# Attention and two gated products on one core: one tile in three normalised on GpSimd, first weights split earlier, products with v reordered

### What is the reference?

```python
scores = scale * np.matmul(q, k.transpose(0, 1, 3, 2))        # q, k, v: 4 x 8 heads x 576 x 64, float32
thresh = np.max(scores, axis=-1, keepdims=True) - tau
scores = np.where(scores >= thresh, scores, -1000000000.0)
attn = np.exp(scores - np.max(scores, axis=-1, keepdims=True))
attn = attn / (np.sum(attn, axis=-1, keepdims=True) + 1e-09)
x = np.matmul(attn, v)                                         # -> 2304 tokens x 512
...
h = x @ w_in;  x = (h * np.clip(h + 3.0, 0.0, 6.0) / 6.0) @ w_out      # 512 -> 2048 -> 512
h = x @ w2_in; y = (np.maximum(h, 0.0) ** 2) @ w2_out                  # 512 -> 2048 -> 512
```

### What does the change do?

Tiles 2, 5, 8, ... of the first block (`POOL_TILES`, eight of them) are normalised by a GpSimd instruction that multiplies by `rinv` and adds `flat`, at the head of GpSimd's tick, with a semaphore of their own; the others stay on ScalarE. The first three weight units are split in ticks 4, 7 and 10 and no longer all in tick 23. `unit_start` runs in ticks 23, 25 and 28 instead of 25, 26 and 28, and ahead of `keep_busy`, which now ends before tick 23. In the lead the high part of q is made one tick earlier, and the order within a tick changes on ScalarE, GpSimd and VectorE; in the slots ScalarE does `upper_prob` before `upper_q`. `times_v` makes all products with `p_hi` first and waits for `p_lo` only after them.

```diff
--- before.py
+++ after.py
@@ -61,6 +61,7 @@
...
 HEADS = 2 * len(JOBS)
+POOL_TILES = [t for t in range(len(TILES)) if JOBS[TILES[t].job].block == 0 and t % 3 == 2]
 assert max(job.length + job.length % P for job in JOBS) <= SPAN
@@ -76,7 +77,8 @@
...
 TICKS = LEAD + len(BLOCKS) * SLOTS + 1
-START_TICKS = [HEAD_TILES + ahead for ahead in (1, 2, 4)]
+FIRST_UNITS = [4 + 3 * unit for unit in range(3)]
+START_TICKS = [HEAD_TILES + ahead for ahead in (-1, 1, 4)]
 BUSY_SLOTS = 58
@@ -138,7 +140,7 @@
...
         CHUNK.append(max(ADD[final] + (0 if n == 0 else 1), LEAD + (n - 1) * SLOTS + 25 if n else 0))
-SPLIT_Q = [-1 if h < 2 else SCORE[FINAL_TILE[h - 2]] + choose(FINAL_TILE[h-2], 2, 0) for h in range(HEADS)]
+SPLIT_Q = [-1 if h < 2 else SCORE[FINAL_TILE[h - 2]] + choose(FINAL_TILE[h-2], 1, 0) for h in range(HEADS)]
 SPLIT_K = [-1 if h < 2 else SCORE[FINAL_TILE[h - 2]] + choose(FINAL_TILE[h-2], 1, 0) for h in range(HEADS)]
...
+        pool_prob_ready = sem("pool_prob_ready")
@@ -291,6 +294,13 @@
         turned = turned_banks[:].rearrange("p b c -> p (b c)")[:, 512 - P:1024]
+
+        def wait_normal(engine, t):
+
+            if t in POOL_TILES:
+                engine.wait_ge(pool_prob_ready, POOL_TILES.index(t) + 1)
+            else:
+                engine.wait_ge(prob_ready, t + 1 - sum(p < t for p in POOL_TILES))
...
@@ -424,9 +434,16 @@
...
                 if t >= PROBS:
-                    pool.wait_ge(prob_ready, t - PROBS + 1)
+                    wait_normal(pool, t - PROBS)
                 nc.gpsimd.tensor_scalar(flat[:, i:i + 1], above[:, i:i + 1], 0.0, 1.0 / (S + 1e-9), ALU.is_gt,
                                         ALU.mult).then_inc(flat_ready, 1)
+
+            def lead_normalise(t):
+                i = t % PROBS
+                pool.wait_ge(rinv_ready, t + 1)
+                pool.wait_ge(flat_ready, t + 1)
+                nc.gpsimd.tensor_scalar(prob[:, i], prob[:, i], rinv[:, i:i + 1], flat[:, i:i + 1], ALU.mult,
+                                        ALU.add).then_inc(pool_prob_ready, 1)
...
@@ -440,19 +457,21 @@
...
                 if tick < LEAD:
+                    for t in NORM_AT[tick]:
+                        if t in POOL_TILES:
+                            lead_normalise(t)
                     for t in MASK_AT[tick]:
...
                             lead_sum(t)
-                    for p in MASK_AT[tick]:
-                        empty_rows(p)
-                    if tick == LEAD - 6:
-                        for unit in range(3):
-                            lower_unit(unit)
-                    for h in SPLIT_QK_AT[tick]:
-                        lower_qk(h)
                     for chunk in CHUNK_AT[tick]:
...
                             lead_x(chunk)
+                    for p in MASK_AT[tick]:
+                        empty_rows(p)
+                    if tick in FIRST_UNITS:
+                        lower_unit(FIRST_UNITS.index(tick))
+                    for h in SPLIT_QK_AT[tick]:
+                        lower_qk(h)
                     for h in SPLIT_V_AT[tick]:
...
@@ -563,25 +582,25 @@
...
                 if tick < LEAD:
-                    if tick == LEAD - 6:
-                        for unit in range(3):
-                            upper_unit(unit)
                     for h in CORR_AT[tick]:
...
                         exponent(t)
+                    for h in SPLIT_Q_AT[tick]:
+                        upper_q(h)
+                    for chunk in CHUNK_AT[tick]:
+                        upper_x(chunk)
                     for h in SPLIT_V_AT[tick]:
                         upper_v(h)
-                    for h in SPLIT_Q_AT[tick]:
-                        upper_q(h)
+                    if tick in FIRST_UNITS:
+                        upper_unit(FIRST_UNITS.index(tick))
+                    for t in NORM_AT[tick]:
+                        if t not in POOL_TILES:
+                            normalise(t)
                     for h in SPLIT_K_AT[tick]:
                         upper_k(h)
-                    for chunk in CHUNK_AT[tick]:
-                        upper_x(chunk)
-                    for t in NORM_AT[tick]:
-                        normalise(t)
                 else:
...
@@ -607,10 +627,10 @@
...
                         upper_g(before[0], before[1], before[3])
+                    for t in UPPER_AT[tick]:
+                        upper_prob(t)
                     for h in SPLIT_Q_AT[tick]:
                         upper_q(h)
-                    for t in UPPER_AT[tick]:
-                        upper_prob(t)
...
@@ -652,7 +672,7 @@
...
                 if t >= PROBS:
-                    dve.wait_ge(prob_ready, t - PROBS + 1)
+                    wait_normal(dve, t - PROBS)
                 nc.vector.reciprocal(rinv[:, i:i + 1], den[:, i:i + 1]).then_inc(rinv_ready, 1)
...
@@ -746,13 +766,13 @@
...
                         share(t)
-                    for chunk in CHUNK_AT[tick]:
-                        if chunk >= PAIRS - 1:
-                            lower_x(chunk)
                     for t in LOWER_AT[tick]:
...
                         mask(t)
+                    for chunk in CHUNK_AT[tick]:
+                        if chunk >= PAIRS - 1:
+                            lower_x(chunk)
                 else:
...
@@ -807,7 +827,7 @@
...
                 source = prob[:, t % PROBS]
-                pe.wait_ge(prob_ready, t + 1)
+                wait_normal(pe, t)
                 if t:
...
@@ -818,18 +838,20 @@
...
                 size = slice(0, job.length)
-                pe.wait_ge(p_lo_ready, FINAL_TILE[h] + 1)
+                pe.wait_ge(p_hi_ready, FINAL_TILE[h] + 1)
                 pe.wait_ge(v_lo_ready, h + 1)
...
                     pe.wait_ge(x_raw_ready, h)
+                for j in range(FULL):
+                    nc.tensor.matmul(pv[:, size], v_st[:, x, j], p_hi[:, x, j + 1, size], start=(j == 0), stop=False)
                 if job.block == 0:
-                    for part in (p_hi, p_lo):
-                        nc.tensor.matmul(pv[:, size], v_st[0:REM, x, FULL], part[0:REM, x, 0, size],
-                                         start=(part is p_hi), stop=False)
+                    nc.tensor.matmul(pv[:, size], v_st[0:REM, x, FULL], p_hi[0:REM, x, 0, size], start=False, stop=False)
+                pe.wait_ge(p_lo_ready, FINAL_TILE[h] + 1)
+                if job.block == 0:
+                    nc.tensor.matmul(pv[:, size], v_st[0:REM, x, FULL], p_lo[0:REM, x, 0, size], start=False, stop=False)
                 else:
-                    nc.tensor.matmul(pv[:, size], v_st[:, x, FULL], p_hi[:, x, 0, size], start=True, stop=False)
+                    nc.tensor.matmul(pv[:, size], v_st[:, x, FULL], p_hi[:, x, 0, size], start=False, stop=False)
                 for j in range(FULL):
-                    nc.tensor.matmul(pv[:, size], v_st[:, x, j], p_hi[:, x, j + 1, size], start=False, stop=False)
                     last = nc.tensor.matmul(pv[:, size], v_st[:, x, j], p_lo[:, x, j + 1, size], start=False,
...
@@ -887,11 +909,11 @@
...
                         turn(t)
-                    if 0 < tick < START_TICKS[0] and not VALUE_AT[tick]:
-                        keep_busy(5)
                     for g in range(EARLY):
...
                             unit_start(g)
+                    if 0 < tick < START_TICKS[0] and not VALUE_AT[tick]:
+                        keep_busy(5)
                     for h in VALUE_AT[tick]:
...
```

### Where does the old version spend its time?

How to read it: one execution, slowest core, us unless ns; L and a number is a source line. 1 busy time by engine, 2 the same in 40 slices (tenths; PEclk the granted TensorE clock), 3 DMA queues, 4 the chain that set the end, 5 groups by cost and what they waited for, 6 DMA issues and landing times.

```text
span 1099.2 us, 18390 instructions
## 1 busy us (share of the span) xinstructions
PE 1081.9 (98%) x5920; PEld 960.0 (87%) x5920; DVE 719.1 (65%) x1757; ACT 778.6 (71%) x1370; POOL 674.3 (61%) x831
## 2 busy tenths in 40 slices
PE   7998999999999999999999999999999999999998
PEld 6888999999888888888888888888888888899998
DVE  6986778877576877683758676755666766433422
ACT  6997797978677878684858786866676766455543
POOL 4667677777566567665565666664655554466564
PEclk9999999999999999999999999999999999999999
DMA  4224443554534444435333344343433222344442
GB/s 152 68 63 136 138 133 111 153 153 134 152 105 119 112 117 120 129 107 148 111 109 121 110 113 118 114 142 112 117 110 104 81 80 74 111 136 126 127 128 88
DMA packets 76848, 128.62 MB, mean 117 GB/s; under 512 B 8656, under 2 KB 26064, under 8 KB 76752
## 3 DMA queue, kind: packets, MB, share of 16 engines
q1 hardware_dynamic: 76464, 127.24, 39.9%
q10 hardware_dynamic: 288, 0.20, 0.1%
HBM read 122.68 MB, written 4.72 MB: 116 GB/s over the span
## 4 chain that ended last, share of the span: by engine, by line
PE 92%; DVE 4%; ACT 2%; issue 1%; POOL 1%; DMA 0%; SPq 0%; ACTq 0%; DVEq 0%; POOLq 0%
PE bank L838 23%; PE bank L840 23%; PE bank L839 23%; PE scores L803 7%; PE turned L815 5%; PE pv L832 3%; PE pv L833 3%; PE bank L882 2%; PE turned L813 1%; DVE top L628 1%; DVE prob L643 1%; PE pv L830 1%; DMA k_raw<-k_in 0%; PE bank L803 0%; PE pv L827 0%
## 5 line engine op out<-in xcount | busy, mean ns | idle before, releaser
L416 POOL TENSOR_TENSOR w_lo<-w_raw,w_hi 128x512 fp32r<-128x512 f32 x320 | 413.2, 1295 | 188.3 <-ACT w_hi L498 183.6
L838 PE MATMUL bank<-x_hi,w_hi 128*128 128x512 f32 (+1 forms) x640 | 239.4, 374 | 1.5 <-DVE g_lo L704 0.6
L838 PE MATMUL bank<-g_hi,w_hi 128*128 128x512 f32 (+1 forms) x640 | 238.2, 372 | 0.1
L498 ACT ACTIVATE w_hi<-w_raw 128x512 fp32r<-128x512 f32 x320 | 199.7, 625 | 53.2 <-PE bank L840 53.1
L840 PE MATMUL bank<-x_hi,w_lo 128*128 128x512 f32 (+1 forms) x640 | 236.0, 369 | 0.0
L839 PE MATMUL bank<-x_lo,w_hi 128*128 128x512 f32 (+1 forms) x640 | 235.9, 369 | 0.0
L840 PE MATMUL bank<-g_hi,w_lo 128*128 128x512 f32 (+1 forms) x640 | 235.9, 369 | 0.0
L839 PE MATMUL bank<-g_lo,w_hi 128*128 128x512 f32 (+1 forms) x640 | 235.6, 368 | 0.0
L628 DVE TENSOR_REDUCE top<-scores 128x1 f32<-128x576 f32 x132 | 99.9, 757 | 107.2 <-PE scores L803 106.0
L520 ACT ACTIVATE p_hi<-turned 128x640 fp32r<-128x640 f32 x144 | 101.7, 706 | 74.6 <-PE turned L815 72.5
L504 ACT ACTIVATE prob<-scores,edge 128x576 f32<-128x576 f32 x132 | 97.8, 741 | 66.5 <-DVE edge L636 65.5
(11 more groups left out here) (74 smaller groups left out, 1736.1 us busy)
## 6 DMA issues: line engine op xcount, KB each, us to landing
w_raw<-weights SPq DMA_DIRECT2D x320, 256.0 KB, 2.7
k_raw<-k_in SPq DMA_DIRECT2D x64, 288.0 KB, 2.8
v_raw<-v_in SPq DMA_DIRECT2D x64, 160.0 KB, 2.2
yT<-y_out SPq DMA_DIRECT2D x12, 256.0 KB, 3.2
q_raw<-q_in SPq DMA_DIRECT2D x15, 192.0 KB, 2.9
q_raw<-q_in SPq DMA_DIRECT2D x16, 160.0 KB, 2.9
q_raw<-q_in SPq DMA_DIRECT2D x16, 128.0 KB, 2.8
q_raw<-q_in SPq DMA_DIRECT2D x16, 96.0 KB, 2.7
```

The source lines that it names most:

```text
L416: nc.gpsimd.tensor_tensor(w_lo[:, slot], w_raw[:, slot], f32(w_hi[:, slot]), ALU.subtract).then_inc(w_lo_ready, 1)
L498: nc.scalar.activation(w_hi[:, slot], w_raw[:, slot], ACT.Copy).then_inc(w_hi_ready, 1)
L838: nc.tensor.matmul(out, w_hi[:, slot, i], moving_hi, start=first, stop=False)
```

### How long did it take before?

| | before |
|---|---|
| median of 3 runs | 1100.96 us (1100.47 to 1101.03) |
| profiled execution, its own time | 1101.04 us |
| span of its trace | 1099.2 us |
| TensorE busy in the span | 1081.9 us (98%) |
| ScalarE busy | 778.6 us (71%) |
| VectorE busy | 719.1 us (65%) |
| GpSimd busy | 674.3 us (61%) |
| share of TensorE in the chain that ended last | 92% |

### What happened to the run time?

Run time stayed within half a per cent, down by 0.17%.

The kernel after takes 1098.88 us (median of 20 runs, 1098.49 to 1099.04), the kernel before 1100.74 us (20 runs, 1100.35 to 1101.03): 1.86 us less, a ratio of 0.9983 (95% interval 0.9976 to 0.999). So it is faster, by 0.17%; the interval lies clear of 1 and reaches from 0.10% to 0.24%, so it does not settle on which side of 0.2% the change lies; the median is just inside.

What follows compares the result with a forecast made beforehand. The prediction took TensorE to bound the whole kernel. It summed 1.8 to 1.9 us at the end of the lead and 0.3 to 0.8 us from slots and ScalarE's relief to about 2.4 us: 1098.5 us, range 1096.9 to 1100.1.

Steps and rivals of the forecast that it cites:

- TensorE bounds the middle of the lead, a lighter ScalarE gives nothing there, and GpSimd has room: Lead, 40 to 60 us: TensorE busy all 20.00 us, GpSimd 12.74; moving normalisations gains and costs nothing, instruction 0.8 to 1.4 us.
- Splitting the units early and dropping useless products gives 0.9 to 1.0 us: End of the lead: without three splits (1.66 us) ahead of p_hi and that tick's useless products, 0.9 to 1.0 us back.
- The last head's products wait for p_hi alone and gain 0.9 us: End of the lead: the last p_lo (0.82 us) runs beside the products' first half, about 0.9 us with the hand-over.
- The order in the slots and the relief of ScalarE may add 0.3 to 0.8 us: Slots and around 75 us: earlier p_hi and a relieved ScalarE may add 0.3 to 0.8 us of gain.
- The strongest way to the slower side: Every third tick: GpSimd's normalisation delays den and rinv, half a microsecond lost in each of eight heads, 1103.2 us; slower 0.06.
- All three terms: Early splits 0.9 to 1.0 us, last head's products about 0.9 us, slots and ScalarE's relief 0.3 to 0.8 us.
- The likeliest case: Whole kernel: faster by over 0.2%, chance 0.55; within 0.2% had 0.39.

### Why was the prediction right or wrong?

The kernel became 1.86 us faster (1100.74 to 1098.88 us). The main cause is the end of the first block's attention, where the last tiles pass one after another through turn, p_hi on ScalarE and p_lo on VectorE. ScalarE used to split three weight units in one go (1.66 us) right in front of a p_hi; splitting them 13 to 19 ticks earlier, and doing nothing else, made the kernel before 1.08 us faster. The second cause is the last head's products with v, which no longer wait for p_lo: with the old order put back into the kernel after, and the stretch in which TensorE then waits filled with useless products, the kernel took 1099.50 us, 0.62 us more. The third, about 0.3 us in the traces, is the order of two splits on ScalarE in the slots.

- **"TensorE bounds the middle of the lead, a lighter ScalarE gives nothing there, and GpSimd has room": right.** TensorE is busy 48.00 of 48 us in that stage before and after, and the stage takes 70.14 and 70.12 us from the first k to the turn of tile 20. GpSimd's normalisation took 0.82 us (0.8 to 1.4 forecast). With all tiles normalised on ScalarE again the kernel took 1099.08 us, 0.20 more, and the stage 70.21 us. That it is TensorE, useless products included, that sets the pace rests on its busy row, in which the ends of products are modelled; no run took the useless products out there.
- **"Splitting the units early and dropping useless products gives 0.9 to 1.0 us": right in mechanism, a little high.** The turns of tiles 20 and 21, between which the splits stood, came 0.85 us closer. The early splits alone bring 1.10 us in the trace, with the useless products still there, so the gain does not come from dropping those. The step that went unseen is that the new early start of unit 0 waits 0.37 us for an x_lo in front of the same turn and gives 0.25 us back.
- **"The last head's products wait for p_hi alone and gain 0.9 us": this term was mis-sized.** From the turn of the last tile to corr it gained 0.65 us. p_lo (0.82 us) is off the chain, with 0.04 us of hand-over, but the ten products themselves now take 2.41 us (85.00 to 87.41) where they took 2.20. The two products of the 64-row part stood first and now stand in the middle, so TensorE changes between 64 and 128 rows twice within the ten and not once, and each change there shows about 0.25 us of "issue" idle on the weight-load row. In the old order the first change came ahead of the ten, and at the last head it was hidden by the wait for p_lo. In the middle of the lead, where nothing waits, both orders take the same time (2.69 and 2.68 us from a turn to the next scores).
- **What the prediction did not say about this step:** the new order pays in full only with the moved `unit_start`. In the kernel before, the order alone gave 0.15 us, because the second unit's products held TensorE until about 0.7 us after the last p_hi had landed. With the new order and the old starts the kernel took 1099.02 us, 0.14 more than after, as what the moved starts give at the last head (0.52 us in the trace) they pay by half at tile 21. And the moved start without the new order is bad: TensorE then stands idle 1.65 us, and 11 of 19 executions took about 1.5 us more. With that stretch filled by useless products none of 11 did.
- **"The order in the slots and the relief of ScalarE may add 0.3 to 0.8 us": right at the lower edge.** With the q split again ahead of p_hi in the slots the kernel took 0.20 us more; the traces differ by 0.3 to 0.5 us from slot 0 to the end. Most of it (0.27 us) is one PSUM bank near 101 us that VectorE frees late, because it got its p_hi late.
- **The strongest way to the slower side, rinv late behind GpSimd's long instruction, did not happen:** the instruction took 0.82 us, less than the 1.10 us that GpSimd used to wait at that place.
- **Sum:** 2.4 us forecast from 1100.96 us, 1.86 us measured from 1100.74 us. All three terms came out below their middle (0.85, 0.65 and 0.30 us, against about 0.95, 0.9 and 0.55). The time of 1098.88 us lies in the range 1096.9 to 1100.1 us, near its likeliest 1098.5. That the time is off by only 0.38 us while the gain is off by 0.54 is luck: with more runs before itself measured 0.22 us lower. The likeliest case, faster by over 0.2%, did not come: 0.17% is within 0.2%.

### What carries over to other kernels?

Where a filled TensorE sets the pace, look for the gain at the ends of the stage, where work is one chain; there an unrelated block on a helper engine costs most of its length (1.10 us of 1.66 here), even if that engine has slack on average. Reordering so that a consumer starts on the first half of its input pays only if the consumer is free at that moment: ask what runs in the gap, and move it in the same change. Here the gap must not stay empty either: an idle stretch of 1.65 us made most executions longer. And when a wait names a releaser, check the time that this releaser ended in both traces; here GpSimd's w_lo was named and VectorE's g_lo was it.

### What did the runs show of the hardware?

- A stretch of 1.65 us in which TensorE idles, 85 us into the kernel, was enough to make 11 of 19 executions about 1.5 us longer, at a mean granted clock of 0.998. Filled with six products, 11 of 11 executions stayed short. The Trainium skill, TensorE: Matmul & The Clock Gate, What's actually happening, says that the array has two clocks, 1.2 and 2.4 GHz, chosen by how busy it has recently been. The spread and its cure fit that, but no profiled execution here shows the clock falling, so the cause of the 1.5 us stays open beyond the idle stretch itself.
- A change between products of 64 and of 128 rows shows 0.17 to 0.25 us of idle time on the weight-load row, in before (52.46 and 53.01 us) and in after (85.90 and 86.45 us).
- At the start the same eight 128x512 products take 3.41 us (from 8.84 us) and then 1.85 us (from 12.94 us) in the chain that ended last in the trace of after, while the granted clock of 0 to 20 us reads 1.00. The slower pace of the first products is seen only in their durations.
- The first load of k landed between 5.50 and 6.18 us in ten profiled executions, and the stage behind it kept its length (70.07 to 70.21 us). So single spans of variants of this kernel can't be compared below 0.7 us; distances between landmarks in kernels with the same edit agree to about 0.15 us.
